# Order of the weight work, of one copy of y and of the last store in a recurrence with a feed-forward block

**Trace summary.** One profiled execution on the slowest core, in us unless ns is written; L12 is line 12 of the kernel. 1 busy time (PEld: TensorE's weight loads), 2 busy tenths in 40 slices (PEclk: granted clock), 3 DMA queues, 4 the chain that ended last, 5 costly groups with the idle time before them and its releaser, 6 DMA issues.

```text
span 992.1 us, 13007 instructions
## 1 busy us (share of the span) xinstructions
PE 985.3 (99%) x4372; PEld 820.1 (83%) x4372; DVE 824.0 (83%) x1187; ACT 712.4 (72%) x1210; POOL 201.5 (20%) x140
## 2 busy tenths in 40 slices
PE   9999999999999999999999999999999999999998
PEld 8888888888888888888888888888888888888886
DVE  7999898887888897888788788788878878887765
ACT  7766677777777767777776776776777777677665
POOL 1534122113103013111210401311121130131000
PEclk9999999999999999999999999999999999999999
DMA  7211101101102100110110210101011011000001
GB/s 249 81 61 43 43 22 43 61 22 43 64 2 64 43 22 22 43 64 22 43 64 1 64 43 21 48 17 64 22 43 64 7 57 43 1 1 26 18 1 43
DMA packets 13794, 42.38 MB, mean 43 GB/s; under 512 B 1440, under 2 KB 2208, under 8 KB 13728
## 3 DMA queue, kind: packets, MB, share of 16 engines
q1 hardware_dynamic: 13584, 41.56, 12.5%
q10 hardware_dynamic: 144, 0.00, 0.0%
HBM read 29.10 MB, written 12.45 MB: 42 GB/s over the span
## 4 chain that ended last, share of the span: by engine, by line
PE 95%; DVE 2%; ACT 1%; issue 1%; DMA 1%; POOL 0%; SPq 0%; ACTq 0%
PE y_ps L956 16%; PE y_ps L958 16%; PE y_ps L957 16%; PE x_ps L938 8%; PE x_ps L939 8%; PE x_ps L940 8%; PE v_ps L940 4%; PE v_ps L938 4%; PE v_ps L939 4%; PE z_ps L940 2%; PE z_ps L938 2%; PE z_ps L939 2%; PE x_ps L910 1%; PE y_ps L921 1%; PE y_ps L922 1%; PE y_ps L923 1%
## 5 line engine op out<-in xcount | busy, mean ns | idle before, releaser
L712 DVE TENSOR_TENSOR g_lo<-g,g_hi 128x512 fp32r<-128x512 f32 (+1 forms) x352 | 272.0, 773 | 45.1 <-ACT g_hi L485 44.4
L956 PE MATMUL y_ps<-g_hi,w_out_hi 128*128 128x512 f32 (+1 forms) x704 | 274.2, 390 | 0.0
L957 PE MATMUL y_ps<-g_lo,w_out_hi 128*128 128x512 f32 (+1 forms) x704 | 273.4, 388 | 0.0
L958 PE MATMUL y_ps<-g_hi,w_out_lo 128*128 128x512 f32 (+1 forms) x704 | 273.3, 388 | 0.0
L485 ACT CAST g_hi<-g 128x512 fp32r<-128x512 f32 (+1 forms) x352 | 209.2, 620 | 16.7 <-DVE g L707 16.4
L956 PEld LDWEIGHTS y_ps<-g_hi,w_out_hi 128*128 128x128 f32 x704 | 132.2, 188 | 28.9 <-ACT y_sb L495 2.3
L958 PEld LDWEIGHTS y_ps<-g_hi,w_out_lo 128*128 128x128 f32 x704 | 132.2, 188 | 26.8
L957 PEld LDWEIGHTS y_ps<-g_lo,w_out_hi 128*128 128x128 f32 x704 | 132.2, 188 | 26.5
L476 ACT ACTIVATE g<-z_ps,half 128x512 f32<-128x512 f32 (+1 forms) x88 | 60.4, 686 | 57.9 <-DVE z_ps L690 56.7
L476 ACT ACTIVATE g<-v_ps,half 128x512 f32<-128x512 f32 (+1 forms) x88 | 60.5, 687 | 55.8 <-DVE v_ps L702 55.8
L696 DVE TENSOR_TENSOR h_sb<-v_ps,h_sb 128x512 f32<-128x512 f32 (+1 forms) x88 | 60.6, 688 | 34.8 <-PE v_ps L940 33.5
(11 more groups left out here) (158 smaller groups left out, 1837.2 us busy)
## 6 DMA issues: line engine op xcount, KB each, us to landing
z_sb<-in_z SPq DMA_DIRECT2D x21, 512.0 KB, 3.6
x_sb<-in_x SPq DMA_DIRECT2D x21, 512.0 KB, 4.2
out_y<-y_sb SPq DMA_DIRECT2D x9, 1024.0 KB, 4.2
w_out_raw<-in_w_out SPq DMA_DIRECT2D x8, 256.0 KB, 7.1
w_in_raw<-in_w_in SPq DMA_DIRECT2D x6, 256.0 KB, 6.0
out_y<-y_sb SPq DMA_DIRECT2D x2, 512.0 KB, 3.0
z_sb<-in_z SPq DMA_DIRECT2D x2, 480.0 KB, 4.5
x_sb<-in_x SPq DMA_DIRECT2D x2, 480.0 KB, 4.1
```

The lines of the kernel that those rows point to most:

```text
L712: nc.vector.tensor_tensor(g_lo[:, u, 0:n], g[:, u, 0:n], g_hi[:, u, 0:n].bitcast(F32), ALU.subtract).then_inc(g_lo_ready[u], 1)
L956: nc.tensor.matmul(out, w_out_hi[:, f, at], g_hi[:, u, 0:n], start=opens, stop=False)
L957: nc.tensor.matmul(out, w_out_hi[:, f, at], g_lo[:, u, 0:n], start=False, stop=False)
L958: return nc.tensor.matmul(out, w_out_lo[:, f, at], g_hi[:, u, 0:n], start=False, stop=closes)
```

**Timings so far.**

| what | before |
|---|---|
| median of 3 runs | 994.37 us (994.07 to 994.38) |
| the profiled execution's own time | 993.85 us |
| its span in the trace | 992.1 us |
| TensorE busy | 985.3 us (99%), 4372 matmuls |
| VectorE busy | 824.0 us (83%) |
| ScalarE busy | 712.4 us (72%) |
| GpSimd busy | 201.5 us (20%) |
| granted TensorE clock | 0.999 of full |
| chain that ended last | PE 95%, DVE 2%, ACT 1%, issue 1%, DMA 1% |

**Task.**

```python
sig = 1.0 / (1.0 + np.exp(-f_logit))
f = lower_bound + (1.0 - lower_bound) * sig
h = f[:, t] * h + (1.0 - f[:, t]) * x[:, t]      # for t in range(6080); batch 2, 256 channels
x = states.reshape(12160, 256)
h = x @ w_in                                      # 256 x 2048
g = h * np.clip(h + 3.0, 0.0, 6.0) / 6.0
y = g @ w_out                                     # 2048 x 256
```

**Change tried.** It moves the weight work (rounding, rests, sums) to other steps v of the head on ScalarE, VectorE and GpSimd, some of it as single operations that were a group. GpSimd makes the rest of the head's second operand in two halves, with rests of w_out between them. In block 1 of each tile the copy of y's second-half bank (channels of d=0) is written ahead of the copy of p1. The last tile is stored in five pieces, not three, the last one issued by ScalarE. TensorE takes the weights' rest ahead of the data's rest in the first two steps. The diff, cut to its core:

```diff
--- before.py
+++ after.py
@@ -28,9 +28,6 @@
 FIRST, SECOND = 0, 1
 CONSTANTS = 4
 BOTH_HI, X_LO, W_LO = range(3)
-SUMS_AT = (5, 11, 12)
-SUM_ROUNDS_AT = (11, 12, 13)
-SUM_RESTS_AT = (19, 21, 22, 23, 25, 26, 27)
...
@@ -277,7 +275,7 @@
                     sp.wait_ge(carry_ready, K * (t + 1) + B * K)
                     if t == 0:
                         for i in range(3):
-                            sp.wait_ge(head_op_ready[i], 1)
+                            sp.wait_ge(head_op_ready[i], 1 if i < K else K)
                     elif k == 0:
                         sp.wait_ge(op_ready[A11_B11], t)
                         sp.wait_ge(t1_ready, t)
...
                 else:
-                    sp.wait_ge(y_copied[SECOND], K * (t + 1))
-                    sp.dma_start(tokens_of(y, t)[:, :, n:2 * n], y_sb[:, :, n:2 * n]).then_inc(y_tail_stored, 16)
+                    for d in range(K):
+                        sp.wait_ge(y_copied[SECOND], K * t + d + 1)
+                        sp.dma_start(tokens_of(y, t)[:, d, n:2 * n], y_sb[:, d, n:2 * n]).then_inc(y_tail_stored, 16)
                     sp.wait_ge(y_copied[FIRST], K * t + 1)
                     sp.dma_start(tokens_of(y, t)[:, 0, 0:n], y_sb[:, 0, 0:n]).then_inc(y_tail_stored, 16)
-                    sp.wait_ge(y_copied[FIRST], K * (t + 1))
-                    sp.dma_start(tokens_of(y, t)[:, 1, 0:n], y_sb[:, 1, 0:n]).then_inc(y_tail_stored, 16)
+                    sp.wait_ge(tail_copied, 1)
+                    sp.dma_start(tokens_of(y, t)[:, 1, 0:n // 2], y_sb[:, 1, 0:n // 2]).then_inc(y_tail_stored, 16)
             sp.wait_ge(y_stored, 16 * (TILES - 1))
-            sp.wait_ge(y_tail_stored, 16 * 3)
+            sp.wait_ge(y_tail_stored, 16 * 5)
...
-            def rest_of_head_op():
+            def rest_of_head_op(k):
                 at = head_tokens(1)
                 pool.wait_ge(head_op_hi_ready, 3)
-                nc.gpsimd.tensor_tensor(op_lo_odd[:, 2:4, 0:HEAD_N[1]], x_sb[:, :, at],
-                                        op_hi_odd[:, 2:4, 0:HEAD_N[1]].bitcast(F32),
+                nc.gpsimd.tensor_tensor(op_lo_odd[:, 2 + k, 0:HEAD_N[1]], x_sb[:, k, at],
+                                        op_hi_odd[:, 2 + k, 0:HEAD_N[1]].bitcast(F32),
                                         ALU.subtract).then_inc(head_op_ready[2], 1)
...
@@ -382,10 +381,11 @@
             rest_of_w_out(2)
             rest_of_w_out(3)
             rest_of_w_out(4)
+            make_s3(0)
+            rest_of_head_op(0)
             rest_of_w_out(5)
-            rest_of_head_op()
             rest_of_w_out(6)
-            make_s3(0)
+            rest_of_head_op(1)
             rest_of_w_out(7)
             make_s3(1)
             make_s3(2)
...
                 at = head_tokens(0)
+                act.wait_ge(head_sig_ready, k + 1)
...
             round_w4(2)
             head_round_op(1)
+            round_w4(3)
             round_w_out(0)
-            round_w4(3)
             act.wait_ge(constants_ready, CONSTANTS)
             for v in range(HEAD):
                 head_clip(v)
                 if v > 0:
                     head_round_g(v - 1)
-                i = v - LEAD
+                if v == 0:
+                    round_w_out(1)
                 if v == 1:
-                    round_w_out(1)
-                if v % 2 == 0 and v > 0 and 3 + v // 2 < BLOCKS:
-                    round_w4(3 + v // 2)
-                if i >= 0 and i % 2 == 1 and 2 + i // 2 < BLOCKS:
-                    round_w_out(2 + i // 2)
-                if i == 0:
+                    round_w4(4)
+                if v == 2:
                     head_sig(2)
-                if i == 5:
+                if v == 4:
+                    round_w_out(2)
+                if v == 5:
+                    round_w4(5)
+                    round_w_out(3)
+                if v == 6:
+                    round_w4(6)
+                    round_w_out(4)
+                if v == 10:
+                    round_w4(7)
+                    round_w_out(5)
                     head_round_op(2)
-                if i == 9:
+                if v == 12:
+                    round_w_out(6)
+                if v == 13:
+                    round_w_out(7)
+                if v == 14:
                     make_sig(0, 0)
-                if i == 10:
+                if v == 15:
+                    round_sums(0)
+                if v == 16:
                     make_sig(0, 1)
-                if i in SUM_ROUNDS_AT:
-                    round_sums(SUM_ROUNDS_AT.index(i))
-                if i == 16:
+                if v == 20:
                     round_op(0, A11_B11)
-                if i == 18:
+                if v == 21:
+                    round_op(0, S1_T1)
+                if v == 22:
                     head_copy_y(0, 0)
-                    round_op(0, S1_T1)
-                if i == 19:
+                if v == 23:
+                    round_sums(1)
+                    round_sums(2)
                     head_copy_y(0, 1)
-                if i == 20:
+                if v == 25:
                     round_op(0, A12_B21)
-                if i == 21:
+                if v == 26:
                     round_op(0, S4_B22)
-                if i == 22:
                     round_op(0, S2_T2)
-                if i == 23:
+                    round_s3(0)
+                if v == 27:
                     make_sig(1, 0)
-                if i == 24:
+                if v == 28:
                     round_op(0, S3_T3)
-                if i == 25:
+                    round_s3(1)
+                if v == 29:
                     round_op(0, A22_T4)
-                if i == 18:
-                    round_s3(0)
-                if i == 25:
-                    round_s3(1)
             for q in range(LAST + 1):
                 t, j = divmod(q, BLOCKS)
                 n = half_span(t)
                 more, beyond = t + 1 < TILES, t + 2 < TILES
                 if q == 0:
                     act.wait_ge(w_s3_lo_ready, 1)
+                if j == 1:
+                    if t > 0:
+                        copy_y(t - 1, SECOND, 0)
+                    else:
+                        head_copy_y(1, 0)
                 copy_p1(q, n)
                 if q == 0:
                     head_round_g(HEAD - 1)
                 else:
                     round_g(q - 1, C12, half_span((q - 1) // BLOCKS))
                     round_g(q - 1, C21, half_span((q - 1) // BLOCKS))
-                if j == 1 and t > 0:
-                    copy_y(t - 1, SECOND, 0)
-                if j == 1 and t == 0:
-                    head_copy_y(1, 0)
                 if j == (2 if t > 0 else 3) and more:
...
@@ -648,8 +659,14 @@
             round_g(LAST, C12, half_span(TILES - 1))
             round_g(LAST, C21, half_span(TILES - 1))
 
-            for h, d in ((SECOND, 0), (SECOND, 1), (FIRST, 0), (FIRST, 1)):
+            for h, d in ((SECOND, 0), (SECOND, 1), (FIRST, 0)):
                 copy_y(TILES - 1, h, d)
+            act.wait_ge(down_done[C21], K * BLOCKS * TILES)
+            for i in range(2):
+                part = slice(i * N // 2, (i + 1) * N // 2)
+                nc.scalar.copy(y_sb[:, K - 1, part], y_ps[:, FIRST, K - 1, part]).then_inc(tail_copied, 1)
+            act.wait_ge(tail_copied, 2)
+            nc.scalar.dma_start(tokens_of(y, TILES - 1)[:, K - 1, part], y_sb[:, K - 1, part]).then_inc(y_tail_stored, 16)
...
-            def sum_weights(i):
+            def sum_weights(i, o):
                 at = GROUPS[i]
                 raw, to = raw_of(at), w7_raw[:, at]
-                for j in range(at.start, at.stop):
-                    dve.wait_ge(w_in_loaded[j], 16)
-                nc.vector.tensor_tensor(to[:, :, S1_T1], raw[:, :, 2], raw[:, :, 3], ALU.add).then_inc(w_sums_ready, 1)
-                dve.wait_ge(w_sums_ready, 3 * i + 1)
-                nc.vector.tensor_tensor(to[:, :, S2_T2], to[:, :, S1_T1], raw[:, :, 0],
-                                        ALU.subtract).then_inc(w_sums_ready, 1)
-                dve.wait_ge(w_sums_ready, 3 * i + 2)
-                nc.vector.tensor_tensor(to[:, :, S4_B22], raw[:, :, 1], to[:, :, S2_T2],
-                                        ALU.subtract).then_inc(w_sums_ready, 1)
+                if o == S1_T1:
+                    for j in range(at.start, at.stop):
+                        dve.wait_ge(w_in_loaded[j], 16)
+                    nc.vector.tensor_tensor(to[:, :, S1_T1], raw[:, :, 2], raw[:, :, 3],
+                                            ALU.add).then_inc(w_sums_ready, 1)
+                elif o == S2_T2:
...
             rest_of_w4(2)
             for v in range(HEAD):
                 head_gate_h(v)
                 if v > 0:
                     head_rest_of_g(v - 1)
-                i = v - LEAD
-                if v % 2 == 1 and 3 + v // 2 < BLOCKS:
-                    rest_of_w4(3 + v // 2)
-                if i in (1, 2):
-                    head_drive(1, i - 1)
```

(110 more changed lines are left out.)

**After the run.** About level: a run takes 0.13% less time than it did.

| what | before | after |
|---|---|---|
| median of 22 runs | 994.23 us (993.89 to 994.91) | 992.88 us (992.42 to 994.02) |
| ratio after to before, 95% interval | | 0.9987 [0.9981, 0.9993] |
| the profiled execution's own time | 993.85 us | 992.97 us |
| its span | 992.1 us | 990.9 us |
| TensorE busy | 985.3 us | 984.9 us |

The kernel is 0.13% faster, 1.35 us: small, but clear of the measurement's uncertainty.

A forecast was written before the change was run, and what follows sets the result against it. TensorE was taken to bound the kernel, busy 985.3 of 992.1 us, with only its bubbles and the end to win. The sum was 994.4 - 0.5 (head) - 0.2 (end) = 993.7 us, range 992.3 to 995.6.

The forecast's parts named there:

- the likeliest case (within 0.2%): Whole kernel: time after the change within 0.2% of the time before, chance 0.64.
- the 0.7 us of the sum: Whole kernel: 0.5 us off for the head and 0.2 us for the end, from 994.4 to 993.7 us.
- The head, forecast at 0.5 us: Head: w_out rest wait goes, gating wait returns in another form, VectorE may lose part again; 0.5 us off.
- the w_out rest: Head: TensorE's wait of about 0.85 us with refill goes, as GpSimd's operand rest is cut in two.
- the late rest of w4(7): Head, block 14: this rest moves behind the gating of v=10, so TensorE waits an estimated 0.5 to 1 us.
- VectorE full, so a gain would be lost again: Head: VectorE, busy 20.00 of 20 us, may make TensorE lose again part of what it gains.
- The copy of y as nothing: Opening of y per tile: TensorE's product, not the first copy, holds p16's copy; the small slip stays, no gain.
- The end, forecast at 0.2 us: Program end: halving the last store on two queues shortens transfer, not the fixed part; about 0.2 us, less a small copy.
- TensorE's first order as nothing: First steps: TensorE's changed order gains nothing, since its next block waits for ScalarE's rounding anyway.
- The way to a slower kernel (996.5 us): Full stretch: late w4(7) rest and uneven VectorE work stall TensorE several times, about 996.5 us; slower by over 0.2%: 0.17.

**Why the prediction was right in its range and off in its sum.**

**The main cause.** The change takes 1.35 us off (994.23 to 992.88 us, ratio 0.9987 [0.9981, 0.9993]). Over a microsecond of it comes from the steps at which ScalarE and VectorE do the weight work in the head: with these steps alone the kernel took 992.97 for 994.40 us. They remove TensorE's two stalls near 36 and 43 us, 1.78 us with the pipeline's refill, and leave one of 0.34 us, which is gone too with GpSimd's new order beside them (in the trace; the median is 992.97 us again). How ScalarE's and VectorE's steps share in this was not tried. The last store in five pieces shortened the end by 0.33 us in three of four profiles (4.09 for 4.42 us from the start of the last matmul to the end of the span) and by 0.07 us in the fourth; alone it took 994.08 for 994.40 us, which the interval of its ratio, [0.9988, 1.0006], doesn't settle. The order on GpSimd alone, the copy of y put ahead, and TensorE's first order give nothing that these runs show.

**The time.** 993.7 us was forecast with a range of 992.3 to 995.6; 992.88 us lies in it, and the likeliest case (within 0.2%) came. The gain was twice the 0.7 us of the sum.

**The head, forecast at 0.5 us: the step that failed.** It was read as two separate stalls, of which one would go (the w_out rest, by GpSimd's split of the operand rest) and the other return in another form (a wait of 0.5 to 1 us for the late rest of w4(7), the last piece of w_in, which TensorE wants from block v=14 on). Both halves missed, and the term was too small: the two stalls of 0.79 and 0.99 us (priced at 0.8 and 0.85 us) went together. With the weight work of all three engines placed anew and nothing else, the kernel took 992.97 for 994.40 us, 1.43 us less.

- GpSimd's order alone took the w_out wait away and gained nothing (994.36 for 994.40 us): a wait for a rest of g at 54.47 us took 0.73 us instead, and VectorE had worked without a break up to it. With the steps of ScalarE and VectorE alone, and GpSimd's old order with its operand rest of 2.76 us in one piece, the w_out wait went as well. Before, ScalarE rounded the w_out piece that GpSimd takes ahead of the operand rest only at 36.95 us, after idling 1.51 us for VectorE's gating of v=10 (the multiplication that makes g of block 10), the same late gating that made TensorE's first stall; with the new steps it rounds it at 32.17 us, and GpSimd's operand rest starts at 36.60 and not at 39.16 us. So by the traces the second stall hung on the same late VectorE as the first, and the operand rest in one piece only added to it.
- The wait for the rest of w4(7) is real but small. With the steps alone it costs 0.34 us; in the whole change it is absent. The prediction took VectorE's time at v=10 from the trace of before (gating at 35.83 us) and asked only what would stand behind it. In the change v=10 is gated at 34.07 us, 1.76 us sooner, of which 1.68 us are already there at v=8 (28.35 for 30.03 us): one scan and one gate (the TENSOR_SCALAR on z_sb) less stand ahead of it, for two short sums more, and VectorE loses less time to operations that run stretched beside GpSimd.

What stretched them can be read in the timeline of the kernel before. Here is a VectorE rest of w_in, which takes 0.68 us when it runs by itself, beside a w_out rest of GpSimd:

```profile
20.91 1.29 POOL L339 TENSOR_TENSOR w_out_lo<-w_out_raw,w_out_hi 128x512 fp32r<-128x512 f32 x1 [4.67 <-ACT w_out_hi L433]
20.97 1.79 DVE L727 TENSOR_TENSOR w_lo<-w_in_raw,w_hi 128x512 fp32r<-128x512 f32 x1
```

From 20 us to the gating of v=10 the stretched operations cost about 2.7 us before (1.11 here, 1.06 for a gate's 1.55 us, 0.54 for a rest of g) and about 1.9 us after (three rests of g at 1.19 to 1.27 us for 0.61). That is a count from the two traces; no run here isolated it. The Trainium skill, page "SBUF — State Buffer", section "Who interferes with whom", says that a VectorE instruction with two SBUF inputs contends with a GpSimd instruction that reads SBUF. The trace agrees for these: rests and scans stretch, and the gating, which reads one operand from PSUM, keeps 0.61 us beside GpSimd. The gate of 1.55 us for 0.49 us stretched too, with one SBUF input, so two inputs are not the only case in this trace.

**VectorE full, so a gain would be lost again.** Right for GpSimd's order alone, where it was lost whole. Wrong for the steps: they give VectorE air (18.83 of 20 us in the stretch from 70 to 90 us, 20.00 before), so nothing came back.

**The copy of y as nothing.** Right by the traces, and for the reason given: the copy of p16 (the output of one of the seven products) is released by TensorE's product, not by the copy that moved away. ScalarE now idles 0.23 us ahead of it, and TensorE's weight load waits the same 0.23 us per tile for the second copy of y. A tile of 1024 tokens takes 81.70 us in every profile, with the copy moved or not; no run moved the copy alone.

**The end, forecast at 0.2 us.** Right in kind, small by 0.13 us: with the tail alone the stretch from the start of the last matmul to the end of the span shrank from 4.42 to 4.09 us. The last store, of 128 KB and not 256 KB and issued by ScalarE, ended the span 2.99 us after its issue for 3.39 us; with two copies of half a bank it was issued only 0.07 us later than with one. One profile of five pieces gave 4.35 us, with 3.25 us from the last issue to the end, so a single execution can lose most of this.

**TensorE's first order as nothing.** No run contradicts it; with the order put back the kernel took 992.48 us and the whole change on the same chip 992.84 us, in ranges that overlap, and from the third step on the two take 976.89 and 976.93 us. As the prediction said, the third step then waits for ScalarE's rounding (0.40 us and 0.82 us in the two profiles of the whole change).

**Why 1.35 us and not 1.78 + 0.33 us.** The whole change measured a second time, on another chip, took 992.84 for 994.53 us: 1.69 us, so part of the shortfall is spread between measurements. From the third step's first matmul to the last of all it took 976.93 us in its second profile, 1.78 us less than before, but 977.57 us in its first. There the 448-column matmuls went every 0.2067 us and not 0.2026 us for about 30 us, which costs about 0.6 us, and the start lay 0.35 us later than before. The rhythm is not fixed by the program, as one program showed both. The third step started at 8.93 to 9.40 us in the three profiles with the old steps on ScalarE and VectorE and at 9.11 to 9.81 us in the five with the new ones; these overlap, and whether the change moves the start stays open. How far the two lower the median can't be said from one or two profiles.

**The way to a slower kernel (996.5 us).** It needed late work to stall TensorE several times in a full stretch. The order on GpSimd alone came nearest, with one new stall of 0.73 us.

**What to carry to other kernels.**

When an in-order engine is full over a stretch, the waits of its consumer can be one debt and not several: here, removing the wait that was seen last only showed the next, while taking work from ahead of the first late result removed both. Before a late operation is priced as a new stall, work out anew when the operation before it ends, as the same change may have moved that too. When two engines slow each other, which pairs run side by side is part of the schedule. By the traces a second engine's work costs less beside operations that keep their length (here the gating); no run tried that by itself.

**What the runs showed of the hardware.**

TensorE has two rhythms for the same instructions at a granted clock of 1.0 (2.4 GHz): 448-column matmuls, each with its own weight load, start every 0.2026 us or every 0.2067 us. The rhythm holds over tens of microseconds and changes at a stall or by itself: the kernel before went over to the slow one at 32 us and came back at the stall of 36.59 us, and of two profiles of one program, one kept the slow rhythm to 44 us and the other left it at 16 us. With 512 columns all profiles show 0.2267 us. What sets it wasn't found.

The beginning of the program scatters more than most changes here are worth: the first matmul of the third step started between 8.93 and 9.81 us over eight profiles, with ScalarE idle for 0.78 to 1.63 us for its first load of w_in.

The same pair of half operand rests on GpSimd took 1.65 and 1.69 us, where the whole took 2.79 us: splitting it for the order's sake cost 0.55 us of GpSimd, off the path.
